# Wider token blocks in the second up projection, with its split weights in a ring refilled from DRAM

## The diff under test

`up2` works in three blocks of 1024 tokens, two halves of 512 columns, in place of four blocks of 768. Its operand, result and temporary tiles grow by a third. To make room, the nine split weights share six places in SBUF. Each is split once, as before, then stored to DRAM (`m_dram`); from the second block on, each round's weights are loaded back, five rounds ahead in the sync engine's order of issue. Four weight blocks are split in `down1` in place of five, and five in the first seven rounds of `up2`. The result of `down1` is stored by token halves, and the split weights of the output projection lie in seven separate tiles.

```diff
+WIDE, BLOCKS2 = 512, 3
+M_SLOTS = 6
...
-        x2_dram = nc.dram_tensor("x2_scratch", (BATCH, P, KD, SEQ), F32, kind="Internal").ap()
+        x2_dram = nc.dram_tensor("x2_scratch", (P, KD, 2, BATCH * HALF), F32, kind="Internal").ap()
+        m_dram = nc.dram_tensor("m_scratch", (9, P, 2, PRODUCTS, 2, P), F32, kind="Internal").ap()
...
+        m_slot = [tile(f"m_slot{i}", a, [2, PRODUCTS, 2, P], F32R) for i, a in enumerate(m_at)]
+        piece_hi = [w12_hi[:, i // 2, i % 2] for i in range(8)] + [m_slot[i % M_SLOTS][:, 0] for i in range(9)]
+        piece_lo = [w12_lo[:, i // 2, i % 2] for i in range(8)] + [m_slot[i % M_SLOTS][:, 1] for i in range(9)]
...
-        up2 = up(2, 3, 3, 8, ((4, 5, 6), (7, 0, 1)), xs2_hi, xs2_lo, [block_views(x2_raw)] * BATCH,
-                 *[[t2_bufs[i]] * BATCH for i in (0, 1, 0)], h2_set,
-                 {(0, 0): 0, (1, 0): 1, (1, 1): 2, (0, 1): 3}, 1, [None, temp2[0], temp2[1]], v_temp2, ALU.max)
+        up2 = up(2, 3, 3, 8, ((7, 0, 1), (4, 5, 6)), xs2_hi, xs2_lo, [block_views(x2_raw)] * BLOCKS2,
+                 *[[t2_bufs[i]] * BLOCKS2 for i in (0, 1, 0)], h2_set,
+                 {(0, 0): 0, (1, 0): 1, (1, 1): 2, (0, 1): 3}, 1, [None, temp2[0], temp2[1]], v_temp2, ALU.max,
+                 None, BLOCKS2, WIDE)
...
-        M_EARLY, M_FROM, M_STEPS = 5, 5, 2
-        M_LATE = (0, 5, 8, 11, 17, 20, 23, 28)
+        M_EARLY, M_FROM, M_STEPS = 4, 5, 2
+        M_LATE = (0, 7, 11, 15, 22, 26, 30, 35)
...
+            def load_x2(b):
+                for i in range(2):
+                    sp.wait_ge(down1.stored[i], 32 * ((WIDE * (b + 1) - 1) // HALF + 1))
+                sp.dma_start(x2_raw[:, :, :].rearrange("p k (t i) -> p (k t) i", t=2),
+                             x2_dram[:, :, :, WIDE * b:WIDE * (b + 1)].rearrange("p k t i -> p (k t) i"))\
+                    .then_inc(x2_loaded, 16)
+
+            def store_weights(k):
+
+                if k >= 3:
+                    sp.wait_ge(m_stored[k % 3], 16 * (k // 3))
+                sp.wait_ge(piece_split, PRODUCTS * (9 + k))
+                sp.dma_start(m_dram[k], m_slot[k % M_SLOTS][:, :, :, :, :].bitcast(F32)).then_inc(m_stored[k % 3], 16)
+
+            def load_weights(q):
+
+                sp.wait_ge(up2.product, up2.done[q - M_SLOTS, 6])
+                for k in range(3):
+                    sp.wait_ge(m_stored[k], 16 * ((min(q - M_SLOTS, 8) - k) // 3 + 1))
+                sp.dma_start(m_slot[q % M_SLOTS][:, :, :, :, :].bitcast(F32), m_dram[q % 9]).then_inc(m_loaded[q % M_SLOTS], 16)
...
+            for q in range(up2.total):
+                b, place, pair = q // 9, q % 9, q // 3
+                if place == 0 and b < BLOCKS2 - 1:
                     sp.wait_ge(up2.items_ready, PRODUCTS * (b + 1))
...
+                    load_x2(b + 1)
+                for k in {0: (0, 1), 1: (2, 3), 2: (4,), 3: (5,), 4: (6,), 6: (7,), 7: (8,)}.get(q, ()):
+                    store_weights(k)
+                if q in (1, 3, 4):
+                    load_m({1: 14, 3: 15, 4: 16}[q])
+                if 9 <= q + 5 < up2.total:
+                    load_weights(q + 5)
...
                 for p, k in m_late_steps(q):
-                    if (p, k) == (15, 0):
+                    if p >= 14 and k == 0:
+
+                        act.wait_ge(up2.product, up2.done[p - 14, 6])
+                        act.wait_ge(m_stored[p - 14], 16)
+                    split_piece(p, k)
...
+                if u is up2 and b > 0 and n == 0:
+                    pe.wait_ge(m_loaded[q % M_SLOTS], 16 * m_turn(q))
...
-            low_item(up2, 0, 6)
+            low_item(up2, 0, 4)
+            low_item(up2, 0, 5)
             make_c12(down1, 7)
             make_t(up2, 0)
+            low_item(up2, 0, 6)
```

More of the change, by code:

```diff
@@ L116 @@
     groups: int
+    blocks: int
+    cols: int
     first_piece: int
@@ L152, in total @@
     def total(self):
-        return BATCH * self.quads
+        return self.blocks * self.quads
     def weight(self, q):
@@ L214, in build @@
         sum_at += [[R + a for a in (74752, 75776, 76800)]] * 2
-        sum_at += [[110592, 111616, 112640], [R + a for a in (109568, 110592, 111616)]] * 2
-        sum_at += [[110592, 111616, 112640]] * 2
-        sum_at += [[R + 90112, 83456, 84480], [110592, 111616, 112640], [R + 90112, 83456, 84480]]
+        sum_at += [[R + a for a in (91136, 92160, 93184)], [R + a for a in (109568, 110592, 111616)]] * 2
+        sum_at += [[R + a for a in (22528, 23552, 24576, 25600)], [R + a for a in (26624, 27648, 109568, 110592)]] * 2
+        sum_at += [[R + a for a in (22528, 23552, 24576, 25600)]]
         piece_sum = [[tile(f"piece_sum{i}_{j}", a, [2 * P]) for j, a in enumerate(sum_at[i])] for i in range(17)]
[L219 to L223, removed]
+        m_at = (R, R + 28672, R + 43008, R + 57344, R + 91136, 28672)
+        m_slot = [tile(f"m_slot{i}", a, [2, PRODUCTS, 2, P], F32R) for i, a in enumerate(m_at)]
+        piece_hi = [w12_hi[:, i // 2, i % 2] for i in range(8)] + [m_slot[i % M_SLOTS][:, 0] for i in range(9)]
+        piece_lo = [w12_lo[:, i // 2, i % 2] for i in range(8)] + [m_slot[i % M_SLOTS][:, 1] for i in range(9)]
         xs_at = [9216 + 6144 * i for i in range(7)] + [66560, 72704]
@@ L243, in build @@
         x2_set = [tile(f"x2_set{i}", R + a, [4, HALF]) for i, a in enumerate((78848, 84992))]
[L246 to L251, removed]
@@ L261, in build @@
-        h2_raw_at = [R + 91136 + 3072 * i for i in range(4)] + [98304 + 3072 * i for i in range(4)]
-        h2_raw = [tile(f"h2_raw{i}", a, [KH, 2 * P]) for i, a in enumerate(h2_raw_at)]
[L263 to L266, removed]
+        x2_raw = tile("x2_raw", 98304, [KD, 2 * WIDE])
@@ new lines, in build @@
+        xs_at = [0, 57344, 8192, 65536, 16384, 73728, 86016, R + 81920]
+        xs2_hi = [tile(f"xs2_hi{i}", a, [2, WIDE], F32R) for i, a in enumerate(xs_at)]
+        xs2_lo = [tile(f"xs2_lo{i}", a + 4096, [2, WIDE], F32R) for i, a in enumerate(xs_at)]
+        t2_bufs = [tile(f"t2_buf{i}", a, [2, WIDE]) for i, a in enumerate((53248, R + 105472))]
+        h2_set = [tile(f"h2_set{i}", a, [4, WIDE]) for i, a in enumerate((43008, R + 71680))]
+        temp2 = [tile(f"temp2_{i}", a, [2, WIDE]) for i, a in enumerate((81920, 94208))]
@@ new lines, in build @@
+        v_temp2 = tile("v_temp2", 51200, [WIDE])
+        mo_raw = tile("mo_raw", 98304, [4, KH, D2])
+        mo_sum = [tile(f"mo_sum{i}", a, [KH, D2]) for i, a in enumerate((R + 105472, 53248, 110592))]
+        mo_at = [R + 14336, R + 57344, R + 63488, R + 91136, R + 97280, 28672, 34816]
+        mo_hi = [tile(f"mo_hi{i}", a, [KH, D2], F32R) for i, a in enumerate(mo_at)]
+        mo_lo = [tile(f"mo_lo{i}", a + 3072, [KH, D2], F32R) for i, a in enumerate(mo_at)]
+        h2_raw_at = [R + 20480, R + 23552, 73728, 76800] + [98304 + 3072 * i for i in range(4)]
@@ new lines, in build @@
+        h2_raw = [tile(f"h2_raw{i}", a, [KH, 2 * P]) for i, a in enumerate(h2_raw_at)]
+        h2_at = [(a, a + 3072) for a in (R, R + 6144)] + [(R + 109568, R + 105472), (53248, 110592)]
+        h2_at += [(a, a + 3072) for a in (R + 28672, R + 34816)]
+        h2_hi = [tile(f"h2_hi{i}", a, [KH, 2 * P], F32R) for i, (a, _) in enumerate(h2_at)]
+        h2_lo = [tile(f"h2_lo{i}", a, [KH, 2 * P], F32R) for i, (_, a) in enumerate(h2_at)]
+        o_set = [tile(f"o_set{i}", R + a, [4, D2]) for i, a in enumerate((43008, 47104, 51200, -R))]
@@ L288, in build @@
         sums_made, piece_hi_done, piece_split = sem("sums_made"), sem("piece_hi_done"), sem("piece_split")
+        m_stored = [sem(f"m_stored{i}") for i in range(3)]
+        m_loaded = [sem(f"m_loaded{i}") for i in range(M_SLOTS)]
         m_sums, h_sums = sem("m_sums"), sem("h_sums")
@@ L303, in up @@
         def up(tag, weights, groups, first_piece, banks, slots_hi, slots_lo, raw, t2, t3, t4, results, places,
-               stores, temps, v_temp, join, done=None):
+               stores, temps, v_temp, join, done=None, blocks=BATCH, cols=HALF):
             both, inner = [sem(f"{x}{tag}") for x in ("product", "s1_done", "t_done", "v_done", "c11_copied",
@@ L308, in up @@
                 inner = [sem(f"{x}{tag}") for x in ("items_hi", "items_ready", "t_made", "c11_joined", "joined")]
-            return Up(weights, groups, first_piece, banks, slots_hi, slots_lo, raw, t2, t3, t4, results, places,
-                      stores, temps, v_temp, join, done or products_done(BATCH * weights * groups),
+            return Up(weights, groups, blocks, cols, first_piece, banks, slots_hi, slots_lo, raw, t2, t3, t4, results, places,
+                      stores, temps, v_temp, join, done or products_done(blocks * weights * groups),
                       *inner[:3], *both[:5], inner[3], *both[5:], inner[4],
@@ L321, in block_views @@
         def block_views(x):
-            return {(j, t): x[:, 2 * j:2 * j + 2, HALF * t:HALF * (t + 1)] for j in range(2) for t in range(2)}
```

(106 more changed lines are left out.)

85 lines of the change are left out of this document (38 added, 47 removed).

## The program it belongs to

```python
def _moe_ref(x, w1, w2, w3, w_out):         # 3072 tokens, 512 -> 1024
    a = x @ w1
    b = x @ w2
    h = a * b @ w3
    return (h @ w_out).astype(np.float32)
...
def _moe2_ref(x, w1, w2, w3, w_out):        # 3072 tokens, 512 -> 768 -> 512
    h = np.maximum(np.maximum(x @ w1, x @ w2), x @ w3)
    return (h @ w_out).astype(np.float32)

def reference(**kwargs):
...
    attn_out = _attn_ref(**attn_kwargs)
    B, H, S, D = attn_out.shape
    x = np.ascontiguousarray(attn_out.transpose(0, 2, 1, 3)).reshape(B * S, H * D)
    x = _moe_ref(x=x, **moe_kwargs)
    return _moe2_ref(x=x, **moe2_kwargs)
```

## Where the time went without the edit

| | |
|---|---|
| time, median of 3 runs | 829.76 us (829.71 to 831.05) |
| the profiled execution: its own time, its span | 827.64 us, 825.8 us |
| TensorE matmul busy | 818.8 us (99%), 5895 instructions |
| VectorE busy | 603.2 us (73%) |
| ScalarE busy | 282.5 us (34%) |
| GpSimd busy | 201.0 us (24%) |
| moved by DMA | 149.10 MB, mean 181 GB/s |
| share of the chain that ended last | PE 95%, DVE 2%, DMA 1% |

### One profiled run, no edit

One profiled execution on the slowest core, in us unless ns is written; L12 is line 12 of the kernel. 1 busy time (PEld: TensorE's weight loads), 2 busy tenths in 40 slices (PEclk: granted clock), 3 DMA queues, 4 the chain that ended last, 5 costly groups with the idle time before them and its releaser, 6 DMA issues.

```text
span 825.8 us, 15016 instructions
## 1 busy us (share of the span) xinstructions
PE 818.8 (99%) x5895; PEld 803.1 (97%) x5895; DVE 603.2 (73%) x1050; ACT 282.5 (34%) x548; POOL 201.0 (24%) x186
## 2 busy tenths in 40 slices
PE   9999999999999999999999999999999999999998
PEld 7889999999999999999999999999999999999998
DVE  5868676875676677898878678865775686896664
ACT  5566561230121213345565422410210220344541
POOL 0035431141322323232310115211211225210000
PEclk9999999999999999999999999999999999999999
DMA  9759993124233345488797232131141132369772
GB/s 357 318 201 367 355 331 120 68 96 182 96 114 142 117 141 211 144 303 321 234 360 263 107 127 65 67 144 68 67 144 67 67 117 91 109 221 336 226 254 103
DMA packets 77143, 149.10 MB, mean 181 GB/s; under 512 B 4752, under 2 KB 54288, under 8 KB 76048
## 3 DMA queue, kind: packets, MB, share of 16 engines
q1 hardware_dynamic: 77072, 148.14, 49.9%
HBM read 91.76 MB, written 56.36 MB: 179 GB/s over the span
## 4 chain that ended last, share of the span: by engine, by line
PE 95%; DVE 2%; DMA 1%; SPq 1%; issue 0%; ACT 0%; POOL 0%; DVEq 0%; POOLq 0%; ACTq 0%
PE bank L850 30%; PE bank L852 30%; PE bank L851 29%; PE bank L895 2%; PE bank L947 2%; DMA kt_sb<-qkv 1%; PE bank L981 1%; PE bank L911 1%; DVE m_lo L1436 1%; PE bank L862 0%; DVE xs_lo L1436 0%; SPq L494 0%; SPq L476 0%; PE bank L869 0%; ACT kt_sb L1202 0%
## 5 line engine op out<-in xcount | busy, mean ns | idle before, releaser
L767 POOL TENSOR_TENSOR h_set<-h_set 128x384 f32<-128x384 f32 x100 | 109.8, 1098 | 348.8 <-DVE h_set L1603 162.9
L850 PE MATMUL bank<-xs_hi,m_hi 128*128 128x384 f32 x504 | 168.9, 335 | 1.3 <-DVE v_temp L1551 0.7
L852 PE MATMUL bank<-xs_hi,m_lo 128*128 128x384 f32 x504 | 168.4, 334 | 0.0
L851 PE MATMUL bank<-xs_lo,m_hi 128*128 128x384 f32 x504 | 168.4, 334 | 0.0
L850 PE MATMUL bank<-xs_hi,w_hi 128*128 128x384 f32 x448 | 150.0, 335 | 0.0
L852 PE MATMUL bank<-xs_hi,w_lo 128*128 128x384 f32 x448 | 149.7, 334 | 0.0
L851 PE MATMUL bank<-xs_lo,w_hi 128*128 128x384 f32 x448 | 149.7, 334 | 0.0
L1551 DVE TENSOR_TENSOR h_set<-h_set,bank 128x384 f32<-128x384 f32 x140 | 77.5, 553 | 62.8 <-PE bank L852 56.4
L1551 DVE TENSOR_TENSOR temp<-temp,bank 128x384 f32<-128x384 f32 x152 | 82.9, 552 | 51.7 <-PE bank L852 51.4
L1155 ACT ACTIVATE h_set<-bank 128x384 f32<-128x384 f32 x56 | 27.6, 493 | 236.9 <-PE bank L852 236.9
L850 PEld LDWEIGHTS bank<-xs_hi,m_hi 128*128 128x128 f32 x504 | 94.6, 188 | 2.6 <-DVE v_temp L1551 1.5
(11 more groups left out here) (112 smaller groups left out, 1369.2 us busy)
## 6 DMA issues: line engine op xcount, KB each, us to landing
h_raw<-h_scratch SPq DMA_DIRECT2D x98, 384.0 KB, 5.4
h_scratch<-h_set SPq DMA_DIRECT2D x28, 768.0 KB, 3.4
h_scratch<-h_set SPq DMA_DIRECT2D x28, 576.0 KB, 2.9
k_sb<-qkv SPq DMA_DIRECT2D x12, 512.0 KB, 5.9
q_sb<-qkv SPq DMA_DIRECT2D x12, 512.0 KB, 6.5
v_sb<-qkv SPq DMA_DIRECT2D x12, 512.0 KB, 5.8
x_scratch<-x_set SPq DMA_DIRECT2D x8, 768.0 KB, 4.4
x_raw<-x_scratch SPq DMA_DIRECT2D x4, 1536.0 KB, 6.8
```

Source lines behind the costliest of these rows:

```text
L767: return nc.gpsimd.tensor_tensor(dst, a, b, ALU.subtract)
L850: nc.tensor.matmul(dst, w_hi, v_hi, start=first, stop=False, skip_group_check=True)
L851: nc.tensor.matmul(dst, w_hi, v_lo, start=False, stop=False, skip_group_check=True)
L852: return nc.tensor.matmul(dst, w_lo, v_hi, start=False, stop=last, skip_group_check=True)
```

## Measured

Change in run time: -0.16%.

The changed kernel takes 827.91 us (median of 20 runs) against 829.0 us for the kernel before in the same comparison: a ratio of 0.9984, 95% interval 0.9977 to 0.9991. It is faster by 1.1 us, 0.16%, where 5.8 us were forecast. The time lies inside the stated range and moved the way that was forecast, but by a fifth of the size; what came is nearer to "same", which was given 0.12, than to "faster", which was given 0.78.

What follows compares the result with a forecast made beforehand. The prediction took TensorE to set the pace where the change acts. From 829.76 us it took 5.5 us for width and about 0.3 us net for smaller stalls and new waits, giving 824.0 us, range 820.0 to 829.5 us.

Steps and rivals of the forecast that it cites:

- The gain of width: Second up projection: 1512 matmuls at 172.4 ns (260.7 us) become 1134 at 225 ns (255.2 us), taking 5.5 us off the path.
- I expect these stalls to shrink by about 1 us: First block of the second up projection: TensorE stalls at VectorE's m_lo splits, 2.4 us lost at 500 to 560 us, shrink.
- the smaller stalls and all new waits: Second up projection: smaller stalls and new waits together were to give about 0.3 us net off the time.
- VectorE's busy share: Steady rounds of the second up projection: 69% before, 70% after (6.6 us of a 9.45 us round), so VectorE doesn't take over.
- I expect them to hide: Reloads of split weights, 1.8 MB per round at 194 GB/s, issued about four rounds ahead, were expected to hide.
- the transitions of blocks: Boundaries between token blocks: transitions stay as they are, and one block boundary goes.
- The rival named in the prediction: Bunched splits at a block's start or late ring weights cost TensorE 4 us at each of two boundaries, 832.5 us; slower 0.10.

## Looking back

### Why the prediction was wrong: the width paid, and new stalls took most of it back

**The main cause.** Matmuls of 512 columns save about 5.0 us in the second up projection, but stalls of TensorE in the same stage grew from 2.3 to 5.5 us and took 3.2 of them back: the stage went from 266.5 to 264.8 us (one execution of each) and the kernel from 829.0 to 827.91 us (medians). The stalls come where VectorE's splits of weights run beside GpSimd's sums and are slowed by them, ahead of a result that TensorE needs, and where small transfers land late behind the stores and reloads of split weights. With the stores and reloads left out and GpSimd's sums of the first block of tokens cut to 8 columns, the stalls fell to 0.6 us and the kernel took 821.74 us, 7.0 us under the kernel before by the medians (5.1 to 7.6 us by the interval of the ratio). Left out alone, the traffic gave 2.8 us in the stage (264.8 to 262.0 us, the kernel at 825.77 us), the small sums alone 1.1 us (263.6 us, the kernel at 826.9 us); together they gave 5.1 us (259.7 us). The two causes hide each other: take one away, and TensorE soon waits on the other.

**The gain of width: right, a little high.** The forecast took 5.5 us off for width, 1512 matmuls of 384 columns at 172.4 ns against 1134 of 512 columns at 225 ns. Its 172.4 ns was 60 us by 348 records, but those that only reach over an edge of the stretch are counted too; with the 0.33 us of a record the 384-column matmul is (60 + 0.33)/348 = 173.4 ns, and the 512-column one, from 134 in 30 us, (30 + 0.39)/134 = 226.8 ns. The gain is 262.2 - 257.2 = 5.0 us. The run with nearly no stalls shows the gain: its 7.0 us under the kernel before are these 5.0 us plus the 1.7 us by which its stalls are below that kernel's, to within the spread of the runs. The Trainium skill, page "TensorE: Matmul & The Clock Gate", section "Back-to-back issue gap", gives N / 2.4 + 2.5 ns for an isolated warm matmul, an estimate of 215.8 ns at 512 columns, and about 131 ns for one in a sustained stream of weight loads and matmuls. The traces of this kernel, such a stream at the full clock, have 226.8 ns and agree with neither; the measurement decides.

**"I expect these stalls to shrink by about 1 us": the step that failed.** The forecast said of the stalls that VectorE's splits cause in the first block that they would shrink, since a longer block leaves more time for the splits, and put the smaller stalls and all new waits together at 0.3 us of gain. Measured, the stalls of the stage grew by 3.2 us. The time of the block was compared with the split work in it. VectorE's busy share, which the forecast used for the steady rounds and had right (70% forecast, 42.09 of 60 us measured), doesn't show such a stall. What mattered is when that work meets GpSimd's. In the changed kernel VectorE's busy time at 500 to 560 us even fell, from 50.83 to 49.51 us, yet TensorE's idle time there rose from 1.30 to 3.19 us. GpSimd, after a wait of 8.6 us for raw weights, did the sums of two weight blocks and one group of results in one run, 514.7 to 527.6 us. Beside it VectorE's operations that take both inputs from SBUF became up to 1.1 us longer (a join 1.78 us in place of 0.69), those with an input from PSUM not at all (0.68 us). TensorE stood for 3.5 us until the result `v` came. With GpSimd's operations at 8 columns and the DMA as busy as in the changed kernel (381 GB/s at 500 to 530 us, against 372), the same work of VectorE took 8.6 us in place of 13.0 and that stall was gone. The slowing itself isn't new: over the first 100 us of the stage VectorE's operations were longer than usual by about 6 us in the kernel before too. New is that 4.3 us of it fall in one stretch of 8 us, from 521 us on, right ahead of a result that TensorE waits for; in the kernel before no 8 us of the stage had over 2.5 us of it. What moved GpSimd's work together there is shown in part only: its 12.9 us without a pause are two shorter runs when the stores and reloads are left out (509.2 to 517.9 and 522.8 to 526.7 us), yet it waited for raw weights about as long in sum (37.0 against 39.4 us). The Trainium skill, page "SBUF — State Buffer", section "SBUF: two separate sides", states that a VectorE operation with two SBUF inputs and a GpSimd one that reads SBUF contend for a shared pair of ports under an exclusive lock, the loser waiting, and that DMA and the engines can't contend there. By that rule the long operations come from GpSimd and not from the transfers, and the traces agree: splits took 1.2 us each beside GpSimd's sums at a DMA share of 0.29, and none was so long at a share of 0.98 with the sums at 8 columns.

**"I expect them to hide": failed in part.** The forecast priced the reloads against the bandwidth of a steady stretch and found room. TensorE did not wait for a single reloaded weight. But the nine stores of 1792 KB in the first block, left out of that sum, and the reloads share one queue with all that is small and urgent. The DMA share over 500 to 560 us is 0.94 where it was 0.27. A 512 KB load of raw weights took up to 14.2 us to land there, where it was at most 7.3 us, and a 1 MB store of sums issued at 545.96 us landed 15.4 us later. ScalarE waited for such stores, three times and 30.7 us, to write the next result; it did so once, 10.0 us, with the reloads alone left out, and never with both left out. TensorE lost 1.6 us just behind the first block boundary to this, where the forecast had the transitions of blocks stay as they are; 0.3 us of it were left with the reloads left out.

**The rival named in the prediction** (4 us lost at each of two block boundaries, 832.5 us) had two parts. Weights arriving late for TensorE: didn't happen. The larger splits bunched at a block's start: VectorE's own work causes no stall, as the run without traffic and with small sums shows (0.6 us in all). Beside GpSimd's sums the splits did cost 3.5 us, two thirds into the first block and not at a boundary. That the time fell inside the stated range, 820.0 to 829.5 us, is owed to the range's width: the growth of the stalls wasn't foreseen.

**What was settled on the way.** Two repairs that treat one symptom failed. With one split step moved a round later the kernel took 828.34 us, no gain, and the stall kept its place; with raw weights issued ahead of the stores it took 831.17 us, slower than before the change, as the stall moved a round forward, 1.6 us went to matmuls at the lower clock behind it, and a store of sums took 14.0 us. How the loss divides between late transfers and GpSimd's sums has no single answer, since 2.8 and 1.1 us alone don't add up to the 5.1 us of both. The run with small sums also let the splits read raw weights in place of the sums; that this alone changed nothing is taken from the list of waits, which has none for the sums, and not from a run of its own.

### What to carry to other kernels

A gain that comes from TensorE's width is small, here 5.0 us over 378 matmuls fewer, some 13 ns each; before paying for it with DRAM traffic, list which small transfers stand in the same queue and which engine's next step waits for them, stores too. Mean bandwidth and an engine's busy share don't show this: look at the time from issue to landing, and at whether VectorE's SBUF work will fall together with GpSimd's.

To separate such causes, remove them one by one and then both at once; here each alone looked small.

### What the runs showed that was not expected

- VectorE's operations slow down one by one beside GpSimd: splits of 256 columns take 0.42 us alone, 1.2 us each in a run of four (4.71 us) and up to 1.5 us in the changed kernel, 128x512 joins 0.69 us and up to 1.78 us; operations with one input from PSUM are spared (0.67 to 0.69 us in the same stretch).
- After a stall TensorE's granted clock can fall to its lower level, 1.2 GHz. In the kernel with one split step a round later it was 0.50 for 528 to 530 us, behind 2 us without a matmul, and five intervals of 512-column matmuls there took 0.43 us each in place of 0.23, 1.0 us in all:

```profile
526.00:528.00 2.00, 0.00 (x0) 0.00 (x0) 1.99 (x3) 0.00 (x0) 0.00 (x0) 0.87 1.14 477
528.00:530.00 2.00, 1.96 (x5) 1.57 (x6) 1.98 (x4) 1.71 (x5) 0.00 (x0) 0.50 0.97 416
```

  In the profile of the changed kernel a longer pause, 3.6 us from one matmul's start to the next, left the clock at 1.00. Over the whole execution the mean granted clock was 0.997 or 0.998 in five of its 20 executions; in those of the kernel before that were made beside the experiments it was never under 0.999.
- The stages ahead of the change vary by more than the result. The first up projection began at 117.2 us in the profile before, at 118.8 us after, and between 117.7 and 120.3 us in the other six, though the change lies behind it. The spans of the two profiled executions, before and after, are both 825.8 us for that reason; only the stage's own length and the medians of many runs show the gain.
